# Six raw buffers for the output weights, the second batch's keys turned in slots 11 to 13, and ScalarE's order inside a slot changed

## The edit

The raw chunks of the output weights get six buffers instead of two. Four of them lie where the second batch's turned keys will be, so that batch's keys are loaded in slot 8 and turned at the ends of slots 11, 12 and 13 instead of all at the end of slot 4. The first six chunks are asked for in slot 3, not after the last slice of w_a and w_b is split. In a slot the split of the chunks comes before the other work of ScalarE and GpSimd. ScalarE does the first exponential, a copy of scores, the second exponential and the other copy of scores, and then the copies of a and b; before, a came ahead of the first exponential and b behind the chunks.

```diff
--- before.py
+++ after.py
@@ -109,11 +109,14 @@
         k_raw = [at(f"k_raw{b}", [P, PR, KC - 1, P], F32, (w_end - KB, v1_at)[b]) for b in range(B)]
         k_tail = [at(f"k_tail{b}", [P, H * D], F32, (w_end - KB - H * D * 4, v1_at + KB)[b]) for b in range(B)]
 
-        RAW, RING = 3, 4
+        RAW, RING, RAWS = 3, 4, 6
         ring_at = top[0]
         w_raw = [at(f"w_raw{i}", [P, DK, FS], F32, ring_at + 4 * DK * FS * i) for i in range(RAW)]
         wo = [at(f"wo{i}", [P, 2, DM], F32R, ring_at + 8 * DM * i) for i in range(RING)]
-        wo_raw = [at(f"wo_raw{i}", [P, DM], F32, ring_at + 8 * DM * RING + 4 * DM * i) for i in range(2)]
+        kt1_at = att_at + 4 * PR * S
+        wo_raw = [at(f"wo_raw{i}", [P, DM], F32, (kt1_at if i < 4 else ring_at + 8 * DM * RING - 16 * DM) + 4 * DM * i)
+                  for i in range(RAWS)]
+        assert 16 * DM <= 4 * PR * S
         top[0] = ring_at + max(4 * DK * FS * RAW, 8 * DM * RING + 8 * DM)
         x2_hi_out = at("x2_hi_out", [P, DK, P], F32R, inv_at)
         x2_lo_out = at("x2_lo_out", [P, DK, P], F32R, xu_at)
@@ -154,7 +157,7 @@
         ld_v = [sem("ld_v0"), sem("ld_v1")]
         ld_q = sem("ld_q")
         ld_w = [sem(f"ld_w{i}") for i in range(RAW)]
-        ld_wr = [sem(f"ld_wr{i}") for i in range(2)]
+        ld_wr = [sem(f"ld_wr{i}") for i in range(RAWS)]
         ld_wo = [sem(f"ld_wo{i}") for i in range(RING)]
         st_wo = [sem(f"st_wo{i}") for i in range(RING)]
         st_x2 = sem("st_x2")
@@ -183,7 +186,8 @@
         UP, DOWN, FREE_UP = 0, 4, 4
 
         LAG_AB = 6
-        KEYS1 = 4
+        KEYS1 = {11: ("tail", 0), 12: (1, 2), 13: (3,)}
+        KEYS1_BY = {n: PR + 1 + sum(len(KEYS1[i]) for i in KEYS1 if i < n) for n in range(11, 15)}
         LAST = NP + LAG_AB - 1
         FO = FF // P
 
@@ -269,18 +273,14 @@
                 w, c = SLICES[i]
                 src = (w_a, w_b)[w].rearrange("(k p) f -> p k f", p=P)[:, :, c * FS:(c + 1) * FS]
                 sp.dma_start(w_raw[i % RAW][:], src).then_inc(ld_w[i % RAW], 16)
-                if i == RAW + 1:
-                    for h in range(H):
-                        load_k(1, h, ld_k1)
-                    load_k_tail(1)
             sp.dma_start(pr_raw[:], probs.rearrange("(t p) e -> p t e", p=P)).then_inc(ld_p, 16)
 
             def load_chunk(g):
-                if g < 2:
-                    sp.wait_ge(po_w, len(SLICES))
-                else:
-                    sp.wait_ge(po_wo, g - 1)
-                sp.dma_start(wo_raw[g % 2][:], w_out[g * P:(g + 1) * P, :]).then_inc(ld_wr[g % 2], 16)
+                if g == 4:
+                    sp.wait_ge(po_w, 6)
+                elif g >= RAWS:
+                    sp.wait_ge(po_wo, g - RAWS + 1)
+                sp.dma_start(wo_raw[g % RAWS][:], w_out[g * P:(g + 1) * P, :]).then_inc(ld_wr[g % RAWS], 16)
 
             def keep_chunk(g):
                 sp.wait_ge(po_wo, g + 1)
@@ -310,14 +310,18 @@
                 if next_q(n) is not None and next_q(n) + 1 < NT:
                     sp.wait_ge(pe_q, next_q(n) + 1)
                     load_q(next_q(n) + 1)
-                if n == 5:
-                    load_chunk(0)
-                    load_chunk(1)
+                if n == 3:
+                    for g in range(RAWS):
+                        load_chunk(g)
                 for g in CHUNKS_IN.get(n, ()):
-                    if g + 2 < FO:
-                        load_chunk(g + 2)
+                    if g + RAWS < FO:
+                        load_chunk(g + RAWS)
                     keep_chunk(g)
-                if n == 2 * PR:
+                if n == 8:
+                    for h in range(H):
+                        load_k(1, h, ld_k1)
+                    load_k_tail(1)
+                if n == 14:
                     sp.wait_ge(ac_k, 2 * (PR + 1))
                     load_v(1)
                 if n == PR * (SPLIT + 2):
@@ -377,12 +381,9 @@
                     pe.wait_ge(ld_k[pr], 32)
                 elif pr == 0:
                     pe.wait_ge(ld_k1, 16 * H)
-                order = (1, 3, 4, 5)
                 if b == 0 and pr >= 2:
-                    pe.wait_ge(ac_k, order[pr - 2])
-                if b:
-                    pe.wait_ge(ac_k, PR + 1 + (0 if pr < 2 else pr))
-                bank = (ps_a, ps_b)[pr % 2]
+                    pe.wait_ge(ac_k, 2 * pr - 3)
+                bank = (ps_a, ps_b)[(pr + b) % 2]
                 for c in range(KC - 1):
                     tr = nc.tensor.transpose(bank[:, c * P:(c + 1) * P], k_raw[b][:, pr, c, :], ident[:])
                 tr.then_inc(pe_k, 1)
@@ -390,7 +391,7 @@
             def keys_tail(b):
                 pe.wait_ge(ld_kt[b], 16)
                 for pr in range(PR):
-                    tr = nc.tensor.transpose(ps_y[:, pr * KL:(pr + 1) * KL], k_tail[b][0:KL, pr * P:(pr + 1) * P],
+                    tr = nc.tensor.transpose((ps_y, ps_a)[b][:, pr * KL:(pr + 1) * KL], k_tail[b][0:KL, pr * P:(pr + 1) * P],
                                              ident[0:KL, 0:KL])
                 tr.then_inc(pe_k, 1)
 
@@ -514,11 +515,11 @@
                     scores(n + 1)
                 if turned_tile(n) is not None:
                     y_transpose(turned_tile(n))
+                if n - 1 in KEYS1:
+                    pe.wait_ge(ac_k, KEYS1_BY[n])
                 if scaled_tile(n) is not None:
                     if m is not None:
                         pe.wait_ge(ac_a, m)
-                    else:
-                        pe.wait_ge(ac_k, 2 * (PR + 1))
                     inv_transpose(scaled_tile(n))
                 if u is not None:
                     h_transpose(u)
@@ -548,10 +549,14 @@
                     q_transpose(next_q(n), ps_a)
                 if pair_of(n) is not None:
                     weighted_sum(pair_of(n))
-                if n == KEYS1:
-                    keys_tail(1)
-                    for pr in range(PR):
-                        keys_pair(1, pr)
+                if n in KEYS1:
+                    pe.wait_ge(ac_a, m + 1)
+                    pe.wait_ge(ac_b, m + 1)
+                for part in KEYS1.get(n, ()):
+                    if part == "tail":
+                        keys_tail(1)
+                    else:
+                        keys_pair(1, part)
 
             def expert_up(e, g, m):
                 n = (e * G + g) * FK + m
@@ -619,11 +624,13 @@
 
             def keys_pair(b, pr):
                 act.wait_ge(pe_k, key_count(b, pr))
-                copy(kT[:, b, pr, 0:(KC - 1) * P], (ps_a, ps_b)[pr % 2][:, :], ACT.Copy).then_inc(ac_k, 1)
+                copy(kT[:, b, pr, 0:(KC - 1) * P], (ps_a, ps_b)[(pr + b) % 2][:, :], ACT.Copy).then_inc(ac_k, 1)
 
             def keys_tail(b):
                 act.wait_ge(pe_k, PR + 2 if b else 2)
-                copy(kT[:, b, :, (KC - 1) * P:S], ps_y[:, 0:PR * KL].rearrange("p (r s) -> p r s", r=PR),
+                if b:
+                    act.wait_ge(po_wo, FO)
+                copy(kT[:, b, :, (KC - 1) * P:S], (ps_y, ps_a)[b][:, 0:PR * KL].rearrange("p (r s) -> p r s", r=PR),
                      ACT.Copy).then_inc(ac_k, 1)
 
             def load_first_q():
@@ -637,12 +644,11 @@
                     act.wait_ge(pe_s, PR * (t - 1))
                 copy(qT[:, t % 2, :, :], bank.rearrange("p (r s) -> p r s", r=PR), ACT.Copy).then_inc(ac_q, 1)
 
-            def scores_out(n):
-                for head in range(2):
-                    act.wait_ge(pe_s, n + 1)
-                    if n >= 2:
-                        act.wait_ge(po_p, 2 * (n - 2) + head + 1)
-                    copy(s_sb[:, (2 * n + head) % 4, :].rearrange("p (a c) -> p a c", a=2), ps_sc[head], ACT.Copy).then_inc(ac_s, 1)
+            def scores_out(n, head):
+                act.wait_ge(pe_s, n + 1)
+                if n >= 2:
+                    act.wait_ge(po_p, 2 * (n - 2) + head + 1)
+                copy(s_sb[:, (2 * n + head) % 4, :].rearrange("p (a c) -> p a c", a=2), ps_sc[head], ACT.Copy).then_inc(ac_s, 1)
 
             def below_top(n, head):
                 act.wait_ge(po_kn, 2 * n + 2)
@@ -720,11 +726,13 @@
                 copy((wa_hi, wb_hi)[w][:, :, c * FS:(c + 1) * FS], w_raw[i % RAW][:], ACT.Copy).then_inc(ac_w, 1)
 
             def chunk_hi(g):
-                act.wait_ge(ld_wr[g % 2], 16 * (g // 2 + 1))
+                act.wait_ge(ld_wr[g % RAWS], 16 * (g // RAWS + 1))
+                if g == 0:
+                    act.wait_ge(po_w, len(SLICES))
                 if g >= RING:
                     act.wait_ge(pe_w, g - RING + 1)
                     act.wait_ge(st_wo[g % RING], 16 * (g // RING))
-                copy(wo[g % RING][:, 0, :], wo_raw[g % 2][:], ACT.Copy).then_inc(ac_wo, 1)
+                copy(wo[g % RING][:, 0, :], wo_raw[g % RAWS][:], ACT.Copy).then_inc(ac_wo, 1)
 
             def expert_hi(which, s, e):
                 raw, hi, loaded, done = ((w1_raw, w1_hi, ld_w1, ac_w1), (w2_raw, w2_hi, ld_w2, ac_w2))[which]
@@ -741,7 +749,8 @@
```

(31 more changed lines are left out.)

## The program it belongs to

```python
# attention: B=2, H=8, S=576, D=64, top_k=32
scores = (q @ k.T) / sqrt(D)
kth    = np.partition(scores, -32, axis=-1)[..., -32:-31]
scores = np.where(scores >= kth, scores, -1e9)
attn   = exp(scores - max) / (sum + 1e-9)
x      = (attn @ v)                      # as 1152 tokens x 512
# gated layer: 512 -> 1536 -> 512
x      = ((x @ w_a) * (x @ w_b)) @ w_out
# four experts, 512 -> 1024 -> 512, weighted by probabilities
out    = sum_e p[:, e:e+1] * (relu(x @ w1[e]) @ w2[e])
```

## Baseline

| | |
|---|---|
| measured time, median of 3 runs | 899.95 us (897.95 to 901.22) |
| the profiled execution's own time | 899.45 us |
| span of the profiled execution | 897.6 us |
| TensorE (PE) busy | 824.0 us, 92% |
| VectorE (DVE) busy | 449.8 us, 50% |
| ScalarE (ACT) busy | 379.8 us, 42% |
| GpSimd (POOL) busy | 309.4 us, 34% |
| mean granted TensorE clock | 0.973 of full speed |
| TensorE's share of the chain that ended last | 76% |
| ScalarE's and issue's shares of that chain | 9% and 6% |

### One profiled run, no edit

One profiled execution on the slowest core, in us unless ns is written; L12 is line 12 of the kernel. 1 busy time (PEld: TensorE's weight loads), 2 busy tenths in 40 slices (PEclk: granted clock), 3 DMA queues, 4 the chain that ended last, 5 costly groups with the idle time before them and its releaser, 6 DMA issues.

```text
span 897.6 us, 13253 instructions
## 1 busy us (share of the span) xinstructions
PE 824.0 (92%) x5048; PEld 715.3 (80%) x5048; DVE 449.8 (50%) x892; ACT 379.8 (42%) x701; POOL 309.4 (34%) x273
## 2 busy tenths in 40 slices
PE   4567687999999999999999999999999999999998
PEld 3345565777788878787888988988998998998997
DVE  3997666788888888888602411211211221211221
ACT  3767556766666666666644401220102310320110
POOL 0776566454545454454633000060004400160000
PEclk9667899999999999999999999999999999999999
DMA  9540463635454555343666850032002200000000
GB/s 233 125 119 23 134 179 129 226 139 176 141 177 141 201 211 175 130 158 125 196 233 219 287 203 1 1 107 81 1 1 94 94 0 1 1 1 32 16 24 35
DMA packets 71614, 102.58 MB, mean 114 GB/s; under 512 B 32512, under 2 KB 48896, under 8 KB 71552
## 3 DMA queue, kind: packets, MB, share of 16 engines
q1 hardware_dynamic: 68912, 99.12, 33.9%
q10 hardware_dynamic: 2640, 2.62, 0.9%
HBM read 88.36 MB, written 13.37 MB: 113 GB/s over the span
## 4 chain that ended last, share of the span: by engine, by line
PE 76%; ACT 9%; issue 6%; POOL 3%; DVE 3%; DMA 3%; ACTq 0%; SPq 0%; POOLq 0%
PE ps L571 22%; PE ps L591 22%; PE ps L500 10%; PE ps L485 7%; PE ps L453 5%; PE ps L424 4%; ACT p_sb L661 3%; ACT s_sb L645 3%; PE ps L433 2%; PE ps L462 2%; DVE m L836 1%; DMA wo_raw<-moe_w_out_in 1%; DVE work L843 1%; POOL p_sb L943 1%; PE ps L468 1%
## 5 line engine op out<-in xcount | busy, mean ns | idle before, releaser
L736 ACT ACTIVATE h_hi<-ps 128x384 fp32r<-128x384 f32 x96 | 47.0, 491 | 271.0 <-PE ps L571 270.8
L836 DVE MAX8 m<-work 128x8 f32<-128x576 f32 x216 | 152.4, 748 | 0.0
L991 POOL TENSOR_TENSOR w_lo<-w_raw,w_hi 128x2048 fp32r<-128x2048 f32 x12 | 55.2, 4627 | 255.0 <-ACT w_hi L732 255.0
L876 DVE SCALAR_TENSOR_TENSOR h_lo<-ps,h_hi 128x384 fp32r<-128x384 f32 x96 | 53.3, 557 | 165.3 <-ACT h_hi L736 165.3
L571 PE MATMUL ps<-x_hi,w_hi 128*128 128x384 f32 x384 | 129.0, 336 | 0.0
L571 PE MATMUL ps<-x_hi,w_lo 128*128 128x384 f32 x384 | 128.9, 336 | 0.0
L571 PE MATMUL ps<-x_lo,w_hi 128*128 128x384 f32 x384 | 128.8, 335 | 0.0
L943 POOL TENSOR_TENSOR p_sb<-s_sb,p_sb 128x576 f32<-128x576 f32 x72 | 100.7, 1421 | 49.8 <-ACT p_sb L651 49.8
L591 PE MATMUL ps<-w_hi,h_hi 128*128 128x512 f32 x288 | 112.2, 390 | 0.0
L591 PE MATMUL ps<-w_hi,h_lo 128*128 128x512 f32 x288 | 112.1, 389 | 0.0
L591 PE MATMUL ps<-w_lo,h_hi 128*128 128x512 f32 x288 | 112.0, 389 | 0.0
(11 more groups left out here) (84 smaller groups left out, 1513.9 us busy)
## 6 DMA issues: line engine op xcount, KB each, us to landing
wo<-wo_d SPq DMA_DIRECT2D x96, 512.0 KB, 5.2
w_raw<-moe_w_in SPq DMA_DIRECT2D x16, 1024.0 KB, 7.0
wo_d<-wo SPq DMA_DIRECT2D x12, 512.0 KB, 4.0
wo_raw<-moe_w_out_in SPq DMA_DIRECT2D x12, 256.0 KB, 2.9
v_sb<-v_in SPq DMA_DIRECT2D x18, 128.0 KB, 3.3
w_raw<-moe_w_b_in SPq DMA_DIRECT2D x3, 768.0 KB, 5.0
x_d<-x_hi_out SPq DMA_DIRECT2D x9, 256.0 KB, 3.2
x_d<-x_lo_out SPq DMA_DIRECT2D x9, 256.0 KB, 3.8
```

Source lines behind the costliest of these rows:

```text
L836: nc.vector.max(m8[:, par, i, 8 * r:8 * r + 8], work[:, i, :]).then_inc(ve_top, 1)
L876: nc.vector.scalar_tensor_tensor(h_lo[:, m, :], ps[:, UP + m % FREE_UP, 0:GN], 0.0, h_hi[:, m, :].bitcast(F32), ALU.max, ALU.subtract).the ...
L991: nc.gpsimd.tensor_tensor(lo[:, s, :], raw[s][:], hi[:, s, :].bitcast(F32), ALU.subtract).then_inc(done, 1)
```

## A guess before measuring

Splitting of the output weights, through chunk landings, was to bound slots 6 to 10, then TensorE with one steady gap. 13 + 12 - 1 = 24 to 25 us saved, so 899.95 becomes 875 us, range 864 to 886 us.

## Timing with the edit

Faster: a run takes 4.5% less time than it did.

| | before | changed |
|---|---|---|
| median | 900.59 us (4 runs) | 860.12 us (4 runs) |
| lowest and highest | 897.95 to 901.71 | 859.01 to 861.14 |
| span of the profiled execution | 897.6 us | 858.9 us |
| mean granted TensorE clock | 0.973 | 0.980 |

The ratio is 0.9554, with an interval of 0.9529 to 0.958: the change saves 40.5 us, 4.5%. The prediction of 875 us had the direction right and the size too small.

The account below looks back on a forecast made before the run.

Parts of the forecast that it names:

- the order's term: Some 26 slots: both exponentials ahead of a and b remove TensorE's 0.46 us gap per slot, 12 us saved.
- that of the chunks: Slots 6 to 10: six buffers asked for in slot 3 remove the waits for chunks, 13 us in the sum.
- that of the keys: Key transposes leave slot 4 for three TensorE-bound slots; early gain partly kept by VectorE, net 1 us lost.
- TensorE bounds the late slots: After slots 6 to 10: TensorE bounds, its turned probabilities waiting for ScalarE's second exponential, 11.1 us in 24 slots.
- The chain ran through the landings of chunks in slots 6 to 10: Slots 6 to 10: with two raw buffers the chain of waits runs through chunk landings of 3.77, 2.71 and 2.82 us.
- one landing of 3.8 us: Slot 6: with the chunks already there, the slot loses the landing of 3.8 us.
- 2 us were taken back for GpSimd: Chunk gain reduced by 2 us, since three chunks in one slot stand ahead of h's low part on GpSimd.
- The late cost: Three later slots bound by TensorE: the moved key transposes with their copies cost perhaps 3 us.
- The strongest case for a slower end: Slots 6 to 13: early keys and chunks stall TensorE, which also waits for a and b; 904 us, chance slower 0.03.

## Afterwards

### Why the direction was right and the size too small

The kernel became 40.5 us faster, from 900.59 to 860.12 us, where 875 us were forecast. The main cause is a pair of nearly equal parts. ScalarE's new order alone, in the kernel before, saves 24.6 us, and 18.5 us are lost when it alone is taken out of the change. The new handling of the output-weight chunks is worth 17.2 us: with the old one alone put back, the kernel took 878.48 us. Of this 12.8 us are the six buffers and their early loads, since with these kept and only the split put late in the slot again it took 865.01 us. The move of the keys is worth 2.8 us, as long as the second batch's values are loaded in slot 14 in any case. The three values of leaving one part out add up to 38.5 of the 40.5 us. The forecast added up to 24 to 25 us and so missed 16: about 6.5 us in the order's term, 4 in that of the chunks and 4 in that of the keys; the last 2 us fall to no single part.

- **TensorE bounds the late slots, with one gap that the order closes: right, but the term was mis-sized.** The forecast multiplied the 0.46 us that the list of waits showed by 26 slots, 12 us. Four late slots went from 46.36 to 43.33 us, 0.76 us each, and the order is worth 18.5 to 24.6 us. This is the largest error of the sum. The 0.46 us is the idle time between the modelled end of one group of five transposes and the start of the next. The starts of the two groups lay 1.20 us apart, and the ten took 1.97 us from the first start to the last end; with no wait they take 1.25 us, 0.72 us less. The trace of before had enough for this: its slot 5 has the ten without a wait between them, 2.53 us at a granted clock of 0.50, which gives 1.27 us at the full clock as an estimate, so 0.70 us a slot and 18 us in 26 slots. In the kernel before, slot 5 and slot 6:

```profile
75.55 2.53 PE L433 MATMUL ps<-ident,p_sb 128*128 128x128 f32 x10 [4.92 <-ACT s_sb L645]
...
88.31 0.74 PE L433 MATMUL ps<-ident,p_sb 128*128 128x128 f32 x5
89.51 0.77 PE L433 MATMUL ps<-ident,p_sb 128*128 128x128 f32 x5 [0.46 <-ACT p_sb L661]
```

- **The chain ran through the landings of chunks in slots 6 to 10: right, and also mis-sized.** 13 us were forecast and 17.2 measured. Slot 6 was the largest miss: one landing of 3.8 us was counted, but the slot went from 19.14 to 10.71 us. In the kernel before, ScalarE stood 5.37 us there for one chunk, with the copies of b and of the turned probabilities behind it in its fixed order, and TensorE's weighted sum waited 7.40 us. ScalarE and TensorE there:

```profile
95.86 0.63 ACT L727 ACTIVATE wo<-wo_raw 128x512 fp32r<-128x512 f32 x1 [5.37 <-DMA wo_raw<-moe_w_out_in]
...
98.11 2.40 PE L453 MATMUL ps<-pT,v_sb 128*64 128x128 f32 x20 [7.40 <-ACT pT L668]
```

- **The low clock was left out of the sum.** In slots 6 to 10 the granted clock was 0.90 and TensorE was busy 60.01 us; with the change it was 0.97 and the same 383 matmuls took 53.00 us. That the chunks cause the low clock is shown by the kernel with only their old handling put back: 0.85 and 60.70 us. With only ScalarE's old order put back the clock stayed at 0.97 and TensorE at 53.95 us, and with ScalarE's new order alone, the chunks as before, the clock was 0.90 again. After the wait of 7.40 us in slot 6 of the kernel before, the granted clock was 0.57 from 98.11 to 102.20 us and the weighted sum took 2.40 us; in the changed kernel the clock was 1.00 there and the sum took 1.31 us. The Trainium skill, "TensorE: Matmul & The Clock Gate", section "HAM oscillation — how this bites in real kernels", describes matmuls that start at half rate after a wait for data; the trace agrees.
- **2 us were taken back for GpSimd: not found.** With three chunks ahead of the low part of h, TensorE waits for neither in slots 6 to 10. Putting the split late in the slot again costs 4.4 us, so the early place is a gain of its own, which the forecast had counted as a loss. The late place makes TensorE wait for the chunk of the same slot, 1.6 us in all; what the rest is was not taken apart.
- **The keys were to cost 1 us net: they bring 2.8 us, but not with all that moves with them.** The forecast said that VectorE, the limit there, would keep part of what slot 4 wins. The limit was another one: ScalarE's five copies of keys held up its masking of the next unit, and through it GpSimd, idle for 6.54 us in the kernel before, in the slot where GpSimd has two slices of 3.4 us each to split. The weighted sum of slot 5 came 5.4 us earlier with the change, 0.65 to 0.87 us of it gained before slot 5. The late cost was forecast at 3 us and is 2.6 us. The 2.8 us compare two kernels that both load the second batch's values in slot 14. Between two kernels with the old chunks and the new order, where the late keys also move that load from slot 8 to slot 14, the late keys took 878.48 us and the early ones 877.17: no gain, so the forecast's small net loss is not refuted there.
- **A cost was not seen.** The second batch's values are now loaded in slot 14 instead of slot 8. Slots 14 and 15 grew from 22.80 to 26.00 us, although the new order shortens slots: in the kernel with the new order alone, which loads the values in slot 8, they take 21.31 us, so the cost is 4.7 us, and slot 16, where the clock is low, is another 2.0 us longer (12.13 against 10.17 us). The issuing queue and then TensorE in the changed kernel's timeline show it:

```profile
174.65 1.29 SPq L237 DMA_DIRECT2D q_raw<-q_in  x2
175.98 4.47 SPq L251 DMA_DIRECT2D v_sb<-v_in  x8
180.49 0.61 SPq L253 DMA_DIRECT2D v_sb<-v_in  x1
181.20 1.51 SPq L292 DMA_DIRECT2D wo<-wo_d  x3
```

```profile
186.04 0.82 PE L486 MATMUL ps<-wo,hT_hi 128*128 128x512 f32 x2 [2.16 <-DMA wo<-wo_d]
```

  The reloads of the split chunks stand behind nine loads of values, which take the queue 5.1 us to issue, and TensorE waits 2.16 us for one of them. They are issued 6.7 us after the weighted sum of slot 14 begins (174.54 us), and 1.5 us after it in the kernel with the new order alone, where TensorE does not wait for them. A kernel with the values' loads behind the reloads was not tried.

The strongest case for a slower end was that the keys and chunks placed ahead of other work would stall TensorE in slots 6 to 13, and that it would wait for a and b instead of for the exponential. Neither came: slots 6 to 10 went from 77.98 to 54.06 us, slots 11 to 13 from 35.16 to 35.65 us, and in the changed kernel's late slots TensorE waits for neither a nor b.

### What to carry to other kernels

Read the cost of a short, regular wait of TensorE from the first start to the last end of the group, with and without the wait, in a slot of the same kind; the idle time in the list of waits was 0.46 us where 0.76 us a slot came back. A wait in the middle of an engine's fixed order holds up all that stands behind it, so put what the busiest engine needs next ahead of work that may wait for a transfer, and give the transfer enough buffers to be early. If TensorE's granted clock is low in the stretch, count its busy time at the higher clock as part of the gain, and when loads are moved, look at what the same queue must issue right after them.

### What the runs showed of the hardware that was not expected

The clock fell after short stops. In slot 15 of the changed kernel TensorE was idle 2.16 us and then 0.42 us for reloads. Up to the end of the first stop the granted clock was 1.00; in the 3.3 us behind it, still in slot 15, it was 0.58, and in the 4.3 us after that 0.53, so nearly all of it at 1.2 GHz, the lower of the two levels (1.2 and 2.4 GHz):

```profile
182.00:186.00 4.00, 1.89 (x14) 1.41 (x12) 4.00 (x9) 3.38 (x6) 2.33 (x4) 1.00 1.04 275
186.00:189.28 3.28, 2.82 (x6) 1.32 (x6) 3.28 (x9) 0.00 (x0) 1.82 (x2) 0.58 1.05 350
189.28:193.60 4.32, 4.32 (x38) 2.82 (x37) 1.73 (x3) 0.00 (x0) 0.00 (x0) 0.53 0.93 368
```

The weighted sum there took 2.40 us instead of 1.31, about one more microsecond in that group alone, and slot 16 took 12.13 us where it took 10.17 us in the kernel with ScalarE's new order alone, which has no such stops. The other four kernels that load the values in slot 14 show the same: with stops of 1.17 and 0.34 us the weighted sum behind them took 2.40 us (ScalarE's old order put back), and with one stop of 2.23 us the clock behind it was 0.59 (the split late in a slot). The kernel with the new order alone kept a clock of 1.00 in the same place, at nearly as high a DMA share (0.91). That the stops alone lowered the clock, and not what else differs between these kernels, was not tested.
